# Attention scores two chunks ahead in two pairs of banks, and the expert plan made inside the expert loop

**Profiler page.** How to read it: one execution, slowest core, us unless ns; L and a number is a source line. 1 busy time by engine, 2 the same in 40 slices (tenths; PEclk the granted TensorE clock), 3 DMA queues, 4 the chain that set the end, 5 groups by cost and what they waited for, 6 DMA issues and landing times. The chain is left out here.

```text
span 894.1 us, 12055 instructions
## 1 busy us (share of the span) xinstructions
PE 672.2 (75%) x4130; PEld 606.3 (68%) x4131; DVE 713.1 (80%) x1036; ACT 552.6 (62%) x860; POOL 321.9 (36%) x316
## 2 busy tenths in 40 slices
PE   0027358675957496597799999999999999999930
PEld 0017347564847495587699888888888888888930
DVE  3999997899799959646678888888788888879761
ACT  5151455365526333665788878978887987987810
POOL 0000005200530000001466657657656666765731
PEclk9999975877687787898999999999999999999985
DMA  8230310332004100472001000100100100010011
GB/s 262 107 142 1 158 53 11 133 86 90 10 27 106 71 19 18 112 295 61 12 0 36 36 1 1 36 36 1 36 35 0 36 35 0 1 36 1 1 71 39
DMA packets 50223, 49.57 MB, mean 55 GB/s; under 512 B 29745, under 2 KB 44593, under 8 KB 47601
## 3 DMA queue, kind: packets, MB, share of 16 engines
q1 hardware_dynamic: 38288, 43.28, 14.5%
q10 hardware_dynamic: 9984, 4.72, 1.9%
q0 software_dynamic: 1888, 0.81, 0.3%
HBM read 37.77 MB, written 15.79 MB: 60 GB/s over the span
## 5 line engine op out<-in xcount | busy, mean ns | idle before, releaser
L1437 POOL TENSOR_TENSOR quad<-quad,hsq 128x512 f32<-128x512 f32 x96 | 126.9, 1321 | 87.6 <-ACT hsq L1484 87.4
L1429 POOL TENSOR_TENSOR g_lo<-g,g_hi 128x512 fp32r<-128x512 f32 x96 | 124.7, 1299 | 69.7 <-ACT g_hi L1509 69.5
L1723 PE MATMUL pA<-w_out_hi,g_hi 128*128 128x394 f32 x384 | 132.7, 346 | 7.4 <-DVE rows L1597 5.1
L1724 PE MATMUL pA<-w_out_lo,g_hi 128*128 128x394 f32 x384 | 131.2, 342 | 0.0
L1725 PE MATMUL pA<-w_out_hi,g_lo 128*128 128x394 f32 x384 | 131.2, 342 | 0.0
L1577 DVE SCALAR_TENSOR_TENSOR num<-g,coef,pR 128x512 f32<-128x512 f32 x96 | 71.7, 747 | 72.9 <-ACT pR L1503 67.9
L1707 PE MATMUL pH<-xT_hi,w_in_hi 128*128 128x512 f32 x288 | 116.0, 403 | 8.8 <-DVE g L1587 5.5
L1709 PE MATMUL pH<-xT_hi,w_in_lo 128*128 128x512 f32 x288 | 114.5, 397 | 0.0
L1708 PE MATMUL pH<-xT_lo,w_in_hi 128*128 128x512 f32 x288 | 114.4, 397 | 0.0
L938 PE MATMUL pS<-q_area,kT 96*128 96x128 f32 x384 | 65.5, 330 | 35.8 <-DVE probs L841 31.9
L1483 ACT ACTIVATE quad<-pH,coef 128x512 f32<-128x512 f32 x96 | 65.4, 681 | 33.0 <-PE pH L1709 32.9
(11 more groups left out here) (212 smaller groups left out, 1519.9 us busy)
## 6 DMA issues: line engine op xcount, KB each, us to landing
qin<-in_q_dram SPq DMA_DIRECT2D x4, 1152.0 KB, 8.8
vt<-in_v_dram SPq DMA_DIRECT2D x24, 192.0 KB, 4.0
kin<-in_k_dram SPq DMA_DIRECT2D x4, 1152.0 KB, 5.1
x_cols<-xout ACTq DMA_DIRECT2D x48, 96.0 KB, 2.1
xT<-x_cols SPq DMA_DIRECT2D x6, 768.0 KB, 4.3
out_dram<-rows SPq DMA_DIRECT2D x6, 768.0 KB, 3.6
are<-in_a_re_dram SPq DMA_DIRECT2D x3, 1152.0 KB, 5.1
aim<-in_a_im_dram SPq DMA_DIRECT2D x3, 1152.0 KB, 7.6
```

Of the source, the lines that this page charges most:

```text
L1429: nc.gpsimd.tensor_tensor(g_lo[:, f % RG, :], g[:, f % RG, :], g_hi[:, f % RG, :].bitcast(f32), ALU.subtract).then_inc(g_split, 1)
L1437: nc.gpsimd.tensor_tensor(quad[:, t, :], quad[:, t, :], hsq[:, t, :], ALU.add).then_inc(quad_ready, 1)
L1723: T.matmul(pA[t][:, 0:W], g_hi[:, f % RG, ts], w_out_hi[:, f, :], start=(f == 0), stop=False)
L1724: T.matmul(pA[t][:, 0:W], g_hi[:, f % RG, ts], w_out_lo[:, f, :], start=False, stop=False)
```

**Timings so far.**

| what | value |
|---|---|
| time, median of 3 runs | 893.24 us (892.47 to 893.32) |
| profiled execution | 895.83 us, span 894.1 us |
| busy share of the span | PE 75%, VectorE (DVE) 80%, ScalarE (ACT) 62%, GpSimd (POOL) 36% |
| granted TensorE clock, mean | 0.909 |
| first 440 us (inputs, attention, start of the rational layer) | DVE busy 357 us, PE 263 us |
| 480 to 830 us (rational layer) | PE busy 341 of 350 us, DVE 291 us |
| 860 to 894 us (end) | DVE busy 14.2 us, POOL 8.4 us, PE 1.2 us |

**Reference program.**

```python
# attention: q, k, v, a_re, a_im are (4, 8, 768, 48)
mag = np.sqrt(a_re * a_re + a_im * a_im)
scale = np.minimum(mag, 0.999) / (mag + 1e-06)
a_re_n, a_im_n = a_re * scale, a_im * scale
for t in range(S):
    new_re = ar * S_re - ai * S_im
    new_im = ar * S_im + ai * S_re
    S_re, S_im = new_re + kv, new_im            # kv = k[t] outer v[t]
    y[:, :, t] = np.einsum('bhd,bhde->bhe', q[:, :, t], S_re)
# rational layer: x is (3072, 384), hidden width 2048
h = x @ w_in
P = a[0] + a[1] * h + a[2] * h * h + a[3] * h * h * h
Q = 1.0 + np.abs(b[0]) * np.abs(h) + np.abs(b[1]) * h * h
x = (P / (Q + 1e-06)) @ w_out
# experts: E = 8, F = 1024
do_compute = x @ w_skip > 0
out = x.copy()
xc = x[do_compute]
e_idx = np.argmax(xc @ w_gate, axis=1)
for e in range(E):
    mask = e_idx == e
    if not mask.any():
        continue
    h = np.maximum(xc[mask] @ w1[e], 0.0)
    y[mask] = gate_w[mask, None] * (h @ w2[e])  # gate_w: softmax weight of the chosen expert
out[do_compute] = xc + y
```

**Modification.** Chunks of even number have their scores in pS, those of odd number in pT. The scores of the first two chunks are made at the start of a batch, and those of chunk c + 2 ahead of the outputs of chunk c. A score group waits for the mask two chunks back, and a mask for the outputs of the chunk two back, whose half of probs it overwrites.

At the end of the rational layer VectorE only counts the tiles. The table is made in the expert phase by VectorE, in the first turn of the loop and only if there is a tile. The four stores of pads that GpSimd issued go to ScalarE's queue as direct stores. The loop over tiles is entered while its first tile lies below a count that is zero where there is no tile.

```diff
+        score_banks = (pS, pT)
...
             def mask(b, c):
+                if c >= 2:
+                    dve.wait_ge(y_ready, b * NC + c - 1)
                 for hh in range(2):
                     dve.wait_ge(scores_ready, (b * NC + c) * 2 + hh + 1)
                     V.tensor_tensor(probs[:, c % 2, hh * HH:(hh + 1) * HH, :],
-                                    pS[hh][:, :].rearrange("s (h t) -> s h t", h=HH),
+                                    score_banks[c % 2][hh][:, :].rearrange("s (h t) -> s h t", h=HH),
                                     causal[:, :].unsqueeze(1).broadcast_to([P, HH, P]), ALU.mult).then_inc(probs_ready, 1)
...
             def scores(b, c, hh):
                 n = (b * NC + c) * 2 + hh
-                if c >= 1:
-                    pe.wait_ge(probs_ready, (b * NC + c - 1) * 2 + hh + 1)
+                if c >= 2:
+                    pe.wait_ge(probs_ready, (b * NC + c - 2) * 2 + hh + 1)
                 for i in range(HH):
                     h = hh * HH + i
                     cols = slice(h * S + c * P, h * S + (c + 1) * P)
-                    last = T.matmul(pS[hh][:, i * P:(i + 1) * P], kTf[:, cols], qTf[:, cols], start=True, stop=True)
+                    last = T.matmul(score_banks[c % 2][hh][:, i * P:(i + 1) * P], kTf[:, cols], qTf[:, cols], start=True, stop=True)
                 last.then_inc(scores_ready, 1)
...
             def first_scores(b):
-                for hh in range(2):
-                    scores(b, 0, hh)
+                for c in range(2):
+                    for hh in range(2):
+                        scores(b, c, hh)
                 if b + 1 < B:
                     turn_ends(b + 1)
                 for hh in range(2):
@@ -962,7 +966,8 @@
 
             def next_scores(b, c):
                 for hh in range(2):
-                    scores(b, c, hh)
+                    if c + 1 < NC:
+                        scores(b, c + 1, hh)
                     if c < NC - 1:
                         keys_by_token(b, c, hh)
...
-        plan = _plan(nc, ctx, sorted_rows, routing)
+        plan = _count(nc, ctx, sorted_rows, routing)
...
             sp.wait_ge(g_used, RG + NGRP * NF)
-            plan["store_first_pads"](sp)
+            plan["store_pads"](sp, 0)
             for n in range(2):
                 sp.wait_ge(out_stored[n], (NGRP // 2 + 1) * 16)
-            plan["wait_first_pads"](sp)
+            plan["wait_pads"](sp, 0)
...
             groups(pool, group, finish)
-            plan["store_pads"](pool)
-            plan["wait_pads"](pool)
             for n in range(2):
                 pool.wait_ge(scattered[n], (NGRP // 2) * TT * 16 + 16)
...
             groups(act, group, finish)
+            plan["store_pads"](act, 1)
+            plan["wait_pads"](act, 1)
...
-                plan["make_table"](dve)
+                plan["count_tiles"](dve)
...
+    def store_pads(eng, half):
+        eng.wait_ge(pads_ready, 1)
+        eng.wait_ge(made, 2)
+        for e in range(half * NSP, (half + 1) * NSP):
+            row = eng.value_load(table[0:1, 3, PADS + e:PADS + e + 1], min_val=0, max_val=NE * REGION - P)
+            eng.dma_start(sorted_rows[bass.ds(row, P), :], empty[:, :]).then_inc(pads_stored[half], 16)
+
+    def wait_pads(eng, half):
+        eng.wait_ge(pads_stored[half], NSP * 16)
+
+    def count_tiles(dve):
+        V = nc.vector
+        done = [0]
+
+        def link(ins):
+            done[0] += 1
+            ins.then_inc(count_step, 1)
+            dve.wait_ge(count_step, done[0])
+
+        dve.wait_ge(made, 2)
+        V.tensor_copy(table[:, 3, PADS:PADS + NE], base[0:1, :]).then_inc(pads_ready, 1)
+        link(V.tensor_tensor(count[:, :], base[0:1, :], region[0:1, :], ALU.subtract))
+        link(V.tensor_scalar(tiles_i[:, :], count[:, :], float(P - 1), None, ALU.add))
+        link(V.tensor_scalar(tiles_i[:, :], tiles_i[:, :], P.bit_length() - 1, None, ALU.logical_shift_right))
+        link(V.tensor_copy(tiles[:, :], tiles_i[:, :]))
+        link(V.tensor_reduce(total[:, 0:1], tiles[:, :], AXIS_X, ALU.add))
+        V.tensor_copy(table[:, 3, 0:1], total[:, 0:1])
+        link(V.tensor_scalar(total[:, 1:2], total[:, 0:1], 1.0, None, ALU.min))
+        link(V.tensor_tensor(table[:, 3, 2:3], total[:, 0:1], total[:, 1:2], ALU.add))
+
+    return dict(prepare=prepare, store_pads=store_pads, wait_pads=wait_pads, count_tiles=count_tiles)
...
-    def store_pads(pool):
-        pool.wait_ge(pads_ready, 1)
-        pool.wait_ge(made, 2)
-        for e in range(NSP, NE):
-            pool.indirect_dma_start(out=sorted_rows[:, :],
-                                    out_offset=bass.IndirectOffsetOnAxis(ap=pad[:, e:e + 1], axis=0),
-                                    in_=empty[:, :], in_offset=None, bounds_check=NE * REGION - 1,
-                                    oob_is_err=False).then_inc(pads_stored, 16)
-
-    def wait_pads(pool):
-        pool.wait_ge(pads_stored, (NE - NSP) * 16)
...
+            turns = eng.value_load(table[0:1, 3, 2:3], min_val=0, max_val=STEPS)
             with eng.Fori(0, STEPS // RING) as ii:
-                with eng.If(ii * RING <= n):
+                with eng.If(ii * RING < turns):
                     for u in range(RING):
                         one(ii, u, ii * RING + u)
...
+                plan["wait_table"](sp)
...
+            plan["prepare"](pool)
...
                         with dve.If(ii < 1):
+                            plan["make_table"](dve)
                             split_expert(0, 0, 0)
```

More of the change, by code:

```diff
@@ L1747, in _, with _count @@
             groups(pe, group, finish)
-def _plan(nc, ctx, sorted_rows, routing):
+def _count(nc, ctx, sorted_rows, routing):
     f32, i32, u32 = mybir.dt.float32, mybir.dt.int32, mybir.dt.uint32
-    NE, REGION, STEPS = routing["experts"], routing["region"], routing["steps"]
-    SLOTS, N = routing["slots"], routing["tokens"]
+    NE, REGION = routing["experts"], routing["region"]
+    N = routing["tokens"]
     ROW = sorted_rows.shape[1]
@@ L1757, in _plan @@
     PADS = table.shape[2] - NE
+    NSP = NE // 2
     def sb(name, shape, dt=f32):
@@ L1765, in _plan @@
     empty = sb("empty", [P, ROW])
[L1766 to L1769, removed]
+    region = sb("region", [1, NE])
     count = sb("count", [1, NE])
     tiles_i = sb("tiles_i", [1, NE], i32)
+    tiles = sb("tiles", [1, NE])
+    total = sb("tiles_total", [1, 2])
+    made = sem("plan_made")
+    pads_ready = sem("pads_ready")
+    pads_stored = [sem(f"pads_stored{n}") for n in range(2)]
+    count_step = sem("count_step")
@@ new lines, in prepare @@
+    def prepare(pool):
+        nc.gpsimd.iota(region[:, :], pattern=[[REGION, NE]], base=0, channel_multiplier=0,
+                       allow_small_or_imprecise_dtypes=True)
+        nc.gpsimd.memset(empty[:, 0:ROW], 0.0).then_inc(made, 1)
+        pool.wait_ge(made, 1)
+        nc.gpsimd.iota(empty[:, ROW - 3:ROW - 2].bitcast(u32), pattern=[[0, 1]], base=N,
+                       channel_multiplier=0).then_inc(made, 1)
+    def store_pads(eng, half):
[4 more added lines that the diff above has]
+            eng.dma_start(sorted_rows[bass.ds(row, P), :], empty[:, :]).then_inc(pads_stored[half], 16)
@@ new lines, in _count, with _plan, sb, sem @@
+    return dict(prepare=prepare, store_pads=store_pads, wait_pads=wait_pads, count_tiles=count_tiles)
+def _plan(nc, ctx, routing):
+    f32, i32 = mybir.dt.float32, mybir.dt.int32
+    NE, REGION, STEPS = routing["experts"], routing["region"], routing["steps"]
+    SLOTS, N = routing["slots"], routing["tokens"]
+    base, table = routing["base"], routing["table"]
+    def sb(name, shape, dt=f32):
+        return ctx.enter_context(nc.sbuf_tensor(name, shape, dt))
+    def sem(name):
+        return ctx.enter_context(nc.semaphore(name))
+    region = sb("plan_region", [1, NE])
+    step = sb("step", [1, STEPS])
+    count = sb("plan_count", [1, NE])
+    tiles_i = sb("plan_tiles_i", [1, NE], i32)
@@ L1787, in _plan, with wait_table @@
     met = turns[:, :, :, :].rearrange("o a n s -> o (a n s)")[:, 0:STEPS * NE].rearrange("o (s e) -> o s e", e=NE)
[L1788 to L1791, removed]
+    constants_made = sem("plan_constants")
+    table_ready = sem("table_ready")
     plan_step = sem("plan_step")
     def prepare(pool):
-        nc.gpsimd.iota(lane[:, :], pattern=[[0, 1]], base=0, channel_multiplier=1,
-                       allow_small_or_imprecise_dtypes=True)
         nc.gpsimd.iota(region[:, :], pattern=[[REGION, NE]], base=0, channel_multiplier=0,
-                       allow_small_or_imprecise_dtypes=True)
+                       allow_small_or_imprecise_dtypes=True).then_inc(constants_made, 1)
         nc.gpsimd.iota(step[:, :], pattern=[[1, STEPS]], base=0, channel_multiplier=0,
[L1800 to L1818, removed]
-    def store_pads(pool):
-        pool.wait_ge(pads_ready, 1)
-        pool.wait_ge(made, 2)
-        for e in range(NSP, NE):
```

(16 more changed lines are left out.)

**After the run.** The kernel now needs 1.1% less time.

| | before | after |
|---|---|---|
| time, median (range) | 893.28 us (892.47 to 897.94, 4 runs) | 884.41 us (883.24 to 885.72, 4 runs) |
| ratio to before, 95% interval | | 0.9887 (0.985 to 0.9925) |
| profiled execution, its span | 895.83 us, 894.1 us | 884.22 us, 882.4 us |

The kernel is 8.9 us faster by the medians.

A forecast was written before the change was run, and what follows sets the result against it. VectorE was taken to carry the attention until 380 us, and GpSimd's four pad stores to end the block. Gains of 7 (attention), 4.8 (pads) and 2 (loop) sum to 13.8 us, giving 879.5 us, range 872 to 886.

The forecast's parts named there:

- 7 us in the attention: Attention, all batches: shorter VectorE waits before masks and carry; last batch nothing or 1 us; together about 7 us.
- Pads: End of the block: GpSimd's four indirect pad stores move to ScalarE's queue, parallel with SyncE's four; takes off 4.8 us.
- Table and loop: Expert phase: VectorE's table goes from the block's end; the skipped first loop turn saves an estimated 2 us of 11.8.
- First two batches: Attention: waits of 0.58 and 1.64 us before the third chunk's masks go, 2.2 us a batch.
- the second chunk's waits: First two batches: VectorE's 1.57 and 1.71 us waits go but gain nothing, as the next instruction waits for ScalarE's square root.
- Third batch: Attention: VectorE takes up the carry at 331.88, TensorE had it at 329.76; with fourth masks away, another 2.1 us.
- What was won early was taken to reach the end: Whole kernel: the attention's 7 us was added in full to 4.8 and 2 at the end, sum 13.8 us.
- The way to the other side: Attention: half-speed TensorE makes VectorE wait 3 to 4 us for outputs in three batches, 897 us; slower given 0.04.

**Why the prediction held as a whole, and which of its terms were off.**

The forecast was 879.5 us with 872 to 886, by 7 us in the attention, 4.8 for GpSimd's stores of pads and 2 for the loop; measured were 884.41 us, 8.9 us less than before. All three terms had the right sign.

Main cause of the gain: the end of the program, where the stores of pads no longer stand in GpSimd's queue behind its stores of rows. In the trace the last slots (the places, worked out by VectorE, where the last rows are stored) come 4.7 us closer to first_result, the small store with which GpSimd begins the expert phase; with the loop's entry it is 5.7 us. The changed end alone took 885.71 us against 893.52 (ratio 0.991, 0.9878 to 0.9942). The changed attention alone took 889.79 us (ratio 0.9945, 0.9918 to 0.9972). By the medians these are 7.8 and 3.7 us, together more than the 8.9 of the whole; the intervals are wide enough for that, but what the attention adds beside the end is not shown.

The 4.9 us that are missing from the forecast gain of 13.8 are these: 1.0 in the attention (6.0 us of 7 were left at the last slots in the traces, 0.8 of them won ahead of the changed code), 1.0 in the loop, 0.1 in the pads, and 2.8 because the two traces, 11.7 us apart, lie further from each other than the medians. The waits of the forecast were read in an execution 2.6 us above its median.

**Pads: right, 4.7 us for 4.8.** The last slots stood 16.84 to 16.92 us ahead of first_result in all four traces with GpSimd's stores of pads, and 12.05 to 12.45 in all four with ScalarE's. The pads used to be issued behind GpSimd's four stores of rows, one every 1.28 us; now ScalarE's queue issues them beside those. The direct stores themselves are not much quicker, four in 4.12 us, so what counts is that they no longer queue behind the rows. The Trainium skill ("DMA: Bandwidth & Descriptors", section "SWDGE vs HWDGE vs iDMA") says that stores issued from GpSimd have their descriptors made in software and those from SyncE and ScalarE in hardware, with the faster setup. The trace agrees in direction, 1.28 us a store against 1.03, though the first are indirect and the second direct, which no run here tells apart.

**Table and loop: 2 us estimated, 1.0 measured.** The trace showed no expert tile, and the prediction put 2 of the 11.8 us behind first_result down to the first turn of the loop, an estimate for which it had no row. The new entry takes 10.4 to 10.8 us in three traces; with the old entry it is 11.7 to 11.9 in four of five traces and 14.1 in one. Moving VectorE's table, some 11 us of instructions, brings only 0.3 us more at the end: with the table put back the last slots stood 12.45 us ahead of first_result in place of 12.16, since the table ended at 869.89, inside the 6.58 us between GpSimd's last store of rows and first_result.

**First two batches: the size was right, 4.5 us for 4.4, the reason is not shown.** The forecast was that the waits ahead of the third chunk's masks, 2.2 us a batch, go because these scores now stand ahead of the first outputs in TensorE's order. The waits are gone. But they also go without the new order: in both kernels in which only TensorE's idle time was filled with scores that nobody reads, the third chunk's masks of the two batches wait for nothing, and the two batches take 169.1 us, less than the 170.0 to 170.6 in the new order; before it was 174.6. With only the end changed the first batch has no such wait either (85.8 us against 88.6 before and 86.6 to 86.7 in the new order), while its second has. So traces of the same order differ in whether these waits stand at all, and that the sizes meet is in part luck. Right was that the second chunk's waits bring nothing: they went, and the wait for ScalarE behind them grew from 0.73 to 4.23 us.

**Third batch: the term that was mis-sized, 2.1 us forecast, 4.9 between the two traces.** The prediction took VectorE's start with the scan's carry from the one trace of before and let TensorE's work keep its speed. From the third batch's first mask to the carry the old order took 19.73, 24.5, 25.9, 19.73 and 16.5 us at a granted clock of 0.83, 0.65, 0.60, 0.83 and 1.00, and the new order 14.8, 15.0 and 18.0 us at 1.00, 1.00 and 0.81. The old-order figures are, in this order, those of the kernel before, the end alone changed, the second banks alone, and the idle time filled with the old and with the changed end. At equal clock the order is worth 1.5 to 1.8 us, near what was forecast; the rest of the 4.9 goes with the clock. The Trainium skill ("TensorE: Matmul & The Clock Gate", the part on the clock gate) says that the gate passes half or all of the pulses by how busy TensorE has lately been. The traces agree that both levels, 1.2 and 2.4 GHz, come and go inside the attention: before the change the granted clock was 0.50 (1.2 GHz) from 296 to 304 us, 1.00 (2.4 GHz) from 306 to 314 and 0.50 again from 316 to 320. But making TensorE busier ahead of this stretch, with unused scores in the old order, came with full speed in one trace and with the 0.83 of before in another, so that rule alone does not tell here which level comes.

**What was won early was taken to reach the end: the step that failed.** The prediction added 7 us of attention to the end as they stood. The trace after the change had won 10.3 us by the third batch and 6.0 by the last slots. From the last batch's keys to the rational layer's first product the new order takes 52.1 to 52.4 us, the old 50.8 to 52.0. About 0.4 us of this lies in the last batch itself (37.2 us in all three traces of the new order, 36.7 to 36.8 in all five of the old), where a mask now waits 3.5 us for outputs. The rest is ahead of it: from the first transpose of the last keys to the batch's first mask it is 10.22 us at a granted clock of 0.73 in place of 9.19 at 0.83 (before, then after):

```profile
376.07:385.26 9.19, 8.12 (x58) 7.73 (x59) 0.00 (x1) 6.22 (x12) 0.00 (x0) 0.83 0.88 343
365.82:376.04 10.22, 9.30 (x58) 8.81 (x59) 0.00 (x0) 6.49 (x12) 0.00 (x0) 0.73 0.91 350
```

Two of the five traces of the old order (the end alone changed, the second banks alone) have the lower clock there too, so this part is not shown to be the change's. The rational layer, whose code is the same, takes 438.8 to 439.6 us in the three traces of the new order and 437.2 to 438.6 in five of the old. Nearly all of the difference between before and after lies in one token group of six, the third: 74.0 to 74.9 us in the new order in place of 72.6 to 72.8. VectorE's waits without a releaser in this group after the change (columns: engine, tile, line, releaser, us in all, times, longest):

```profile
DVE num L1582 <- issue: 2.0, 1, 2.0
DVE g L1586 <- issue: 1.3, 1, 1.3
```

and before:

```profile
DVE num L1577 <- issue: 2.2, 1, 2.2
```

A second pause of 1.3 us, in which VectorE waits for nothing that the trace shows, stands in this group in all three traces of the new attention and in none of the five of the old order. What it is was not tried. At last the matmuls that rank the last group ran more at half speed, 0.7 us more; this is also seen with the end alone changed, so it does not need the new attention.

**The way to the other side did not come about, but its mechanism is there.** It had VectorE wait 3 to 4 us for outputs in three batches, at half speed. VectorE waited for outputs 1.5 us in the third batch after the change, and 4.7 us with the attention alone at a clock of 0.81; in the first two batches not at all.

**Order and banks.** With the second pair of banks alone, in the old order, the time was 896.06 us against 893.52 (ratio 0.9974 to 1.0057): the banks are what the order needs, and bring nothing by themselves. The new order is not shown to be needed for the gain either: the old order with the idle time filled and the end changed took 880.74 us (880.50 to 880.98), below every run of the whole change, while the same filling with the end as before took 892.76, not told apart from before. Why the two differ is open.

**What to carry to other kernels.**

Issue the last stores on a queue that has nothing else to do. Here the stores behind GpSimd's own ended the block, and taking 11 us of VectorE's work off beside them brought 0.3 us. Before a wait in one trace is priced, look at the granted clock of the stretch in which its releaser worked; a single trace gives the wait at that clock only, and another execution may not have the wait at all. Before a gain is put down to a new order of work, try the old order with the idle time filled by work that nobody reads. And time won early has to be followed to the end through the later pieces, at rows that both traces have, since pieces of unchanged code can take some of it back.

**What the runs showed of the hardware that was not expected.**

The same matmuls at nearly the same place had a granted clock of 0.60 to 1.00 in kernels that differ little, and the stretch took 16.5 to 25.9 us with it in the old order. Timed runs of the kernel before spread over 889.38 to 902.71 us, those with the new attention alone over 888.48 to 893.34: the fastest are 0.9 us apart and the slowest 9.4. With the end alone changed the runs begin at 883.89 us, 0.7 above the lowest of the whole change. So the lowest times of the old and the new order are nearly the same here, and only the old order had much longer ones (25 runs against 10, and 10 against 4). The mean granted clock goes with the time within one kernel: of the 25 runs of the kernel before, the five under 891 us had 0.908 to 0.912 and the six above 898 us 0.896 to 0.903. The old order with full speed in the third batch's stretch, which is that with the idle time filled and the end changed, had four runs within 0.5 us.

VectorE paused 1.3 us in the middle of unchanged code, in the three traces of the new attention, whose masks have one more wait each from the third chunk on, and in none of the five others; the trace calls it issue, and no run here tells more.
